# Local attention with routed experts: head pairs as block diagonals in the score and output matmuls, and routing constants laid out per partition

## The chip, the cores and the metric

The kernel runs on one core of one Trainium2 chip. The metric is the device time of one execution in microseconds (us), lower is better. Engines are named as in the profile: PE (TensorE matmuls), PEld (TensorE weight loads), DVE (VectorE), ACT (ScalarE), POOL (GpSimd), SP (SyncE, which issues DMAs here). A difference of 0.5% of this time, some 5.5 us, is about what a measurement of this kernel can tell from no change.

## The reference

Three layers follow one another on 3072 tokens of 512 numbers, all in float32: chunked local attention with eight memory keys, a mixture of eight experts with the single best expert per token, and a dense layer with an ELU.

```python
# q, k, v: [4, 8, 768, 64]; mem_k, mem_v: [4, 8, 8, 64]
for c in range(24):                       # chunks of 32 queries
    k_ctx = k[:, :, max(0, 32*c - 16):min(768, 32*c + 40)]
    k_full = concatenate([mem_k, k_ctx])  # at most 64 keys
    a = softmax(0.125 * q_c @ k_full.T)
    out_c = a @ v_full
x = out as [3072, 512]
logits = x @ w_gate + modality_bias[modality_id]
e = argmax(logits);  p = softmax(logits)[e]
x = p * (relu(x @ w1[e]) @ w2[e])         # w1[e]: [512, 1024]
h = x @ w_in                              # [512, 2048]
return elu(h) @ w_out
```

## The kernel before

The program is three blocks with a barrier between them, each with one hand-written instruction stream per engine and semaphores between the streams. The change lies in the first block, `attention_and_routing`; `experts` and `last_layer` stay as they are.

**One tile** is 128 tokens of one batch entry with all eight heads, and there are 24 of them. Heads are taken in four pairs (`PAIRS`), and the 128 tokens are four chunks of 32 (`CPT`). A chunk sees a window of 56 keys and 8 memory keys, 64 (`KEYS`) in all. The host lays q and k out with the head dimension on the partitions: the even head of a pair on partitions 0 to 63, the odd head on 64 to 127. So `score(g)` (line 296) makes 4 x 2 x 4 = 32 matmuls for a tile: 64 contraction rows, 32 stationary columns (the queries of a chunk), 64 moving columns (its keys). They write four column groups of 32 output partitions, in two PSUM banks, one for even and one for odd heads. A float32 matmul is two passes in the profile, so that 32 matmuls are 64 MATMUL and 64 LDWEIGHTS records. `outputs(g)` (line 342) does the same with the transposed probabilities as stationary operand and 65 moving columns of v, whose last column of ones yields the softmax sum.

**The order on PE** (line 367) is a software pipeline over steps s: `score(s+1)`, `turn_probs(s)` (four transposes), `turn_x(s-1)` (four transposes), `gate(s-2)` (four matmuls against the routing weights), in every sixth step `ranks`, then `outputs(s)`. PE runs this in order:

```python
score(0)
for s in range(N_TILES):
    if s + 1 < N_TILES:
        score(s + 1)
    turn_probs(s)
    ...
    outputs(s)
```

**The other engines.** DVE masks and takes row maxima and differences (`shift_scores`, line 458), sums and divides (`sums`, `divide`, lines 474 and 481), and does the routing arithmetic once per batch entry. ACT takes the exponent (`exponents`, line 388) and copies transposes out of PSUM (`copy_probsT`, `copy_xT`). POOL makes constants, then scatters token rows to the experts' regions, six indirect DMAs per batch entry. SP loads `qk_in` (768 KB a tile) and `v_win` (520 KB) into four buffers each (`NBUF`); a buffer's next load waits until `scored` or `summed` frees it (lines 241 and 244).

**At the start** ACT issues three small DMAs before its first exponent: `wg`, `mod_raw` (24 pieces of 8 bytes for every partition, line 412) and `bias_rows` (line 413). The engine's own instructions stand behind these issues in its stream.

Of the kernel before, what the change touches and what calls it, by code (L numbers as in the profile page):

```python
# [26 lines left out]
E = 8  # L27
# [29 lines left out]
QK_COLS = PAIRS * P + PAIRS * CPT * KEYS  # L57
# [49 lines left out]
def attention_and_routing(nc, io, dram, keep, w1, staging, first_staged):  # L107
# [10 lines left out]
    with ctx:  # L118
# [10 lines left out]
        qk_in = [sb(f"qk_in{j}", [P, QK_COLS]) for j in range(NBUF)]  # L129
        v_win = [sb(f"v_win{j}", [P, CPT, PAIRS, HD + 1]) for j in range(NBUF)]  # L130
        shifted = [sb(f"shifted{j}", [P, 2, PAIRS, KEYS]) for j in range(2)]
        probs = [sb(f"probs{j}", [P, PAIRS, 2, KEYS]) for j in range(2)]
        probsT = [sb(f"probsT{j}", [P, PAIRS, P]) for j in range(2)]
        row_max = [sb(f"row_max{j}", [P, 2, PAIRS]) for j in range(2)]
        row_sum = [sb(f"row_sum{j}", [P, 2, PAIRS]) for j in range(2)]
        row_inv = [sb(f"row_inv{j}", [P, 2, PAIRS]) for j in range(2)]
# [7 lines left out]
        mod_raw = sb("mod_raw", [P, N_TILES, 2], I32)  # L144
        mod = sb("mod", [P, N_TILES])
# [55 lines left out]
        SC = PAIRS * KEYS  # L201
        OC = PAIRS * (HD + 1)
        scores = [psS[j][:, :, 0:SC].rearrange("p h (r k) -> p h r k", r=PAIRS) for j in range(2)]
        outs = psO[:, :, 0:OC].rearrange("p h (r d) -> p h r d", r=PAIRS)

        lg_ps = psO[:, 0, OC:OC + TPB * E]
        rk_ps = psO[:, 1, OC:OC + TPB * E]
        n_ps = psO[:, 1, OC + TPB * E:OC + TPB * E + E]
# [15 lines left out]
        setup = sem("setup")  # L224
# [5 lines left out]
        def k_of(g):  # L230
            return qk_in[g % NBUF][:, PAIRS * P:QK_COLS].rearrange("p (r c k) -> p r c k", r=PAIRS, c=CPT)

        def q_of(g):
            return qk_in[g % NBUF][:, 0:PAIRS * P].rearrange("p (r s) -> p r s", r=PAIRS)
# [22 lines left out]
        def _(pool):  # L257
# [20 lines left out]

            def scatter(b):
# [13 lines left out]
        def _(pe):  # L293
            pe.wait_ge(pool_consts, 5)

            def score(g):

                j, use = g % NBUF, g // NBUF
                pe.wait_ge(qk_loaded[j], 16 * (use + 1))
                if g >= 2:  # L300
                    pe.wait_ge(shifted_ready, g - 1)
                q = q_of(g)
                for r in range(PAIRS):
                    for odd in range(2):
                        for c in range(CPT):
                            rows = slice(HD * odd, HD * odd + HD)
                            last = nc.tensor.matmul(scores[g % 2][CHUNK * c:CHUNK * c + CHUNK, odd, r, :],
                                                    q[rows, r, CHUNK * c:CHUNK * c + CHUNK],
                                                    k_of(g)[rows, r, c, :], start=True, stop=True)
                last.then_inc(scored, 1)  # L310

            def turn_probs(g):
# [4 lines left out]
                for r in range(PAIRS):  # L317
                    last = nc.tensor.transpose(psT[:, P * r:P * r + P], probs[g % 2][:, r, :, :].rearrange("p h k -> p (h k)"), ident[:, :])
# [68 lines left out]
        def _(act):  # L387
            def exponents(g):
# [3 lines left out]
                nc.scalar.activation(probs[g % 2][:, :, :, :].rearrange("p r h k -> p h r k"), shifted[g % 2][:, :, :, :], ACT.Exp,  # L392
# [19 lines left out]
            act.dma_start(mod_raw[:, :, :], modality.bitcast(I32).rearrange("(t p two) -> p t two", p=P, two=2)).then_inc(consts_loaded, 16)  # L412
            act.dma_start(bias_rows[:, :, :], modality_bias.partition_broadcast(P)).then_inc(consts_loaded, 16)
# [23 lines left out]
        def _(dve):  # L437

            s = Chain(dve, setup)
            s.link(nc.vector.memset(chosen[:, :, :], 0.0))  # L440
# [798 lines left out]
```

## Time and profile before

| | us |
|---|---|
| median of 3 runs | 1101.19 (1100.89 to 1106.27) |
| the profiled execution | 1100.33 |
| its span, first to last instruction | 1098.7 |
| PE busy | 1002.7 (91%) |
| PEld / DVE / ACT / POOL busy | 826.7 / 452.8 / 259.1 / 174.5 |
| mean granted TensorE clock | 0.938 |
| moved by DMA | 90.60 MB |

The span is a start of 24 us until the first output matmuls, then the 24 tiles until about 154 us, then routing tables until about 183 us, and experts and last layer until the end. Granted clock 1.00 is 2.4 GHz and 0.50 is 1.2 GHz; a value between is a stretch that holds both. An idle time whose releaser is "issue" is one in which the engine waited for nothing that the profile shows. The queue "q8 instruction" carries instructions to the engines.

### The profile page before, as it was taken

What the parts mean: (1) busy time and instruction counts of PE and PEld (TensorE: products, weight loads), DVE (VectorE), ACT (ScalarE), POOL (GpSimd) and SP (SyncE); (2) the same over time, 40 slices, a digit from 0 to 9 for tenths busy, and PEclk for the clock granted to TensorE, in tenths of its full rate; (3) what the DMA queues carried; (4) which work ended last, traced back from release to release, by engine and by line L of the source; (5) the groups of instructions that cost most, each with busy time, mean ns of one, the idle gap of its engine ahead of it and who ended that gap; (6) DMA issues with size and microseconds to landing.
All of it is one profiled execution on the core that took longest, in us unless ns stands there. A gap on an engine that the chain in (4) does not pass through costs nothing.

```text
span 1098.7 us, 19550 instructions
## 1 busy us (share of the span) xinstructions
PE 1002.7 (91%) x7466; PEld 826.7 (75%) x7467; DVE 452.8 (41%) x784; ACT 259.1 (24%) x406; POOL 174.5 (16%) x125
## 2 busy tenths in 40 slices
PE   2787872989999999999489999999999999999998
PEld 2776771778888888887378888888878888888886
DVE  2463544311222121222565455554545545555444
ACT  1331321311122112211122222222222222222221
POOL 1020222378300360000840100100010010000000
PEclk9886655999999999999699999999999999999999
DMA  6876718344411251110310110100011011000000
GB/s 237 281 279 228 269 62 281 140 143 170 181 39 38 65 175 47 38 48 19 125 39 1 39 38 1 39 30 10 1 41 39 1 39 39 1 1 33 7 1 38
DMA packets 33024, 90.60 MB, mean 82 GB/s; under 512 B 7104, under 2 KB 7104, under 8 KB 32960
## 3 DMA queue, kind: packets, MB, share of 16 engines
q1 hardware_dynamic: 15120, 46.60, 12.0%
q0 software_dynamic: 9216, 33.03, 8.9%
q10 hardware_dynamic: 8624, 10.01, 2.5%
q8 instruction: 52, 0.85, 0.3%
q14 instruction: 12, 0.10, 0.0%
HBM read 66.31 MB, written 23.33 MB: 82 GB/s over the span
## 4 chain that ended last, share of the span: by engine, by line
PE 50%; DVE 1%; DMA 0%; issue 0%; ACT 0%; POOL 0%; POOLq 0%
PE psA L1054 8%; PE psA L1055 8%; PE psR L1069 8%; PE psR L1070 8%; PE psR L1068 8%; PE psA L1056 8%; PE psG L1043 1%; DVE gx L1124 1%; DVE g L1149 0%; DMA gx<-ys,slot_all 0%; DVE gxl L1128 0%; POOL gx L1011 0%; DVE g L1146 0%; DVE g L1151 0%; DVE staging L1137 0%
## 5 line engine op out<-in xcount | busy, mean ns | idle before, releaser
L1054 PE MATMUL psA<-gxh,W 128*128 128x512 f32 x384 | 155.1, 404 | 4.7 <-DVE g L1151 3.0
L1055 PE MATMUL psA<-gxl,W 128*128 128x512 f32 x384 | 153.4, 399 | 0.0
L1056 PE MATMUL psA<-gxh,W 128*128 128x512 f32 x384 | 152.8, 398 | 0.0
L1068 PE MATMUL psR<-W,gh 128*128 128x512 f32 x384 | 152.2, 396 | 0.0
L1069 PE MATMUL psR<-W,gh 128*128 128x512 f32 x384 | 152.1, 396 | 0.0
L1070 PE MATMUL psR<-W,gl 128*128 128x512 f32 x384 | 152.0, 396 | 0.0
L1105 ACT ACTIVATE g<-g 128x512 f32<-128x512 f32 x96 | 60.7, 632 | 292.4 <-DVE g L1146 292.4
L1146 DVE TENSOR_SCALAR g<-psA 128x512 f32<-128x512 f32 x96 | 66.3, 691 | 134.0 <-PE psA L1056 133.6
L790 PE MATMUL psH<-W,xh 128*128 x216 | 88.3, 409 | 7.1 <-DVE xl L899 3.5
L1153 DVE TENSOR_TENSOR gl<-g,gh 128x512 fp32r<-128x512 f32 x96 | 66.7, 694 | 67.0 <-ACT gh L1107 67.0
L861 ACT ACTIVATE h<-psH 128x512 f32<-128x512 f32 x54 | 32.3, 598 | 246.2 <-PE psH L792 246.2
L1054 PEld LDWEIGHTS psA<-gxh,W 128*128 128x128 f32 x384 | 73.0, 190 | 22.6 <-DVE g L1151 3.4
L1107 ACT ACTIVATE gh<-g 128x512 fp32r<-128x512 f32 x96 | 60.7, 632 | 123.0 <-DVE g L1151 123.0
L1056 PEld LDWEIGHTS psA<-gxh,W 128*128 128x128 f32 x384 | 73.0, 190 | 17.4
L792 PE MATMUL psH<-W,xl 128*128 x216 | 85.8, 397 | 0.0
L1055 PEld LDWEIGHTS psA<-gxl,W 128*128 128x128 f32 x384 | 73.0, 190 | 16.9
L791 PE MATMUL psH<-W,xh 128*128 x216 | 85.7, 397 | 0.0
L1068 PEld LDWEIGHTS psR<-W,gh 128*128 128x128 f32 x384 | 72.2, 188 | 17.6
L1070 PEld LDWEIGHTS psR<-W,gl 128*128 128x128 f32 x384 | 72.2, 188 | 17.5
L1069 PEld LDWEIGHTS psR<-W,gh 128*128 128x128 f32 x384 | 72.2, 188 | 17.3
L811 PE MATMUL psY<-W,hh 128*128 x208 | 83.4, 401 | 0.0
L813 PE MATMUL psY<-W,hl 128*128 x208 | 81.3, 391 | 0.0
(156 smaller groups left out, 1293.0 us busy)
## 6 DMA issues: line engine op xcount, KB each, us to landing
qk_in<-in_qk SPq DMA_DIRECT2D x24, 768.0 KB, 6.6
v_win<-in_v SPq DMA_DIRECT2D x24, 520.0 KB, 4.6
staging<-in_moe_w POOLq DMA_DIRECT2D x10, 1024.0 KB, 5.9
rows<-xs SPq DMA_DIRECT2D x28, 256.0 KB, 2.7
ys<-y ACTq DMA_DIRECT2D x26, 256.0 KB, 2.0
out<-staging SPq DMA_DIRECT2D x24, 256.0 KB, 2.1
staging<-in_moe_w_in POOLq DMA_DIRECT2D x4, 1024.0 KB, 7.2
staging<-in_moe_w_out POOLq DMA_DIRECT2D x4, 1024.0 KB, 5.7
```

The source lines that it names most:

```text
L790: nc.tensor.matmul(psH[:, n, :], xh[j][:, kk, :], w_high, start=(kk == 0), stop=False)
L791: nc.tensor.matmul(psH[:, n, :], xh[j][:, kk, :], w_low, start=False, stop=False)
L792: last = nc.tensor.matmul(psH[:, n, :], xl[j][:, kk, :], w_high, start=False, stop=(kk == KD - 1))
L811: nc.tensor.matmul(psY[j][:, :], hh[:, kk, :], w_high, start=(kk == 0), stop=False)
L813: last = nc.tensor.matmul(psY[j][:, :], hl[:, kk, :], w_high, start=False, stop=(kk == KF - 1))
L1054: nc.tensor.matmul(psA[f % 2][:, :], w_in_at(0, kk, f), xh[j][:, kk, :], start=(kk == 0), stop=False)
L1055: nc.tensor.matmul(psA[f % 2][:, :], w_in_at(0, kk, f), xl[j][:, kk, :], start=False, stop=False)
L1056: last = nc.tensor.matmul(psA[f % 2][:, :], w_in_at(1, kk, f), xh[j][:, kk, :], start=False, stop=(kk == KD - 1))
L1068: nc.tensor.matmul(psR[t][:, :], gh[f % 4][:, rows], w_out_at(0, f), start=(f == 0), stop=False)
L1069: nc.tensor.matmul(psR[t][:, :], gh[f % 4][:, rows], w_out_at(1, f), start=False, stop=False)
L1070: last = nc.tensor.matmul(psR[t][:, :], gl[f % 4][:, rows], w_out_at(0, f), start=False, stop=(f == KF2 - 1))
L1153: nc.vector.tensor_tensor(gl[f % 4][:, :], g[:, :], gh[f % 4][:, :].bitcast(F32), ALU.subtract).then_inc(gl_ready, 1)
```

## The change

The score and output matmuls take both heads of a pair at once. The stationary operand has all 128 partitions (both heads' queries, or both heads' probabilities); the moving operand is a block diagonal of 2 x 64 or 2 x 65 columns: the even head's keys on partitions 0 to 63 with zeros under them, then the odd head's keys on partitions 64 to 127 with zeros above. So a tile has 16 score and 16 output matmuls of 32 x 128 and 32 x 130. The zeros are written once per buffer at the start, by DVE for buffers 0 and 1 and by POOL for 2 and 3; every tile's loads then fill the other halves, in two DMAs of 64 partitions each for `qk_in` and two for `v_win`. Heads lie in natural order in the scores, so that they take one PSUM bank; the routing outputs (`lg_ps`, `rk_ps`, `n_ps`) get banks of their own. The host lays `modality_id` and `modality_bias` out per partition, and ACT runs a one-element exponent (`warm`) before the first tile.

```diff
-        qk_in = [sb(f"qk_in{j}", [P, QK_COLS]) for j in range(NBUF)]
-        v_win = [sb(f"v_win{j}", [P, CPT, PAIRS, HD + 1]) for j in range(NBUF)]
+        qk_in = [sb(f"qk_in{j}", [P, K_COLS + Q_COLS + K_COLS]) for j in range(NBUF)]
+        v_win = [sb(f"v_win{j}", [P, 2, V_COLS]) for j in range(NBUF)]
...
-        psS = [pb(f"psS{j}", [P, 2, BANK]) for j in range(2)]
+        psS = [pb(f"psS{j}", [P, BANK]) for j in range(2)]
+        psG = pb("psG_", [P, BANK])
+        psK = pb("psK", [P, BANK])
...
+        def empty_halves(j):
+            return (qk_in[j][HD:P, 0:K_COLS], qk_in[j][0:HD, K_COLS + Q_COLS:2 * K_COLS + Q_COLS],
+                    v_win[j][HD:P, 0, :], v_win[j][0:HD, 1, :])
...
-                sp.dma_start(qk_in[j][:, :], qk[g]).then_inc(qk_loaded[j], 16)
+                sp.dma_start(qk_in[j][0:HD, 0:K_COLS + Q_COLS], qk[g, 0:HD]).then_inc(qk_loaded[j], 16)
+                sp.dma_start(qk_in[j][HD:P, K_COLS:2 * K_COLS + Q_COLS], qk[g, HD:P]).then_inc(qk_loaded[j], 16)
...
-                sp.dma_start(v_win[j][:, :, :, :].rearrange("p c r d -> p (c r d)"), v[g]).then_inc(v_loaded[j], 16)
+                sp.dma_start(v_win[j][0:HD, 0, :], v[g, 0:HD]).then_inc(v_loaded[j], 16)
+                sp.dma_start(v_win[j][HD:P, 1, :], v[g, HD:P]).then_inc(v_loaded[j], 16)
...
+            pool.wait_ge(pool_consts, 11)
+            for j in range(2, NBUF):
+                for n, half in enumerate(empty_halves(j)):
+                    nc.gpsimd.memset(half, 0.0).then_inc(zeros_set[1], 1)
+                    pool.wait_ge(zeros_set[1], 4 * (j - 2) + n + 1)
...
+                if g < NBUF:
+                    pe.wait_ge(zeros_set[g // 2], 4 * (g % 2 + 1))
...
                 for r in range(PAIRS):
-                    for odd in range(2):
-                        for c in range(CPT):
-                            rows = slice(HD * odd, HD * odd + HD)
-                            last = nc.tensor.matmul(scores[g % 2][CHUNK * c:CHUNK * c + CHUNK, odd, r, :],
-                                                    q[rows, r, CHUNK * c:CHUNK * c + CHUNK],
-                                                    k_of(g)[rows, r, c, :], start=True, stop=True)
+                    for c in range(CPT):
+                        last = nc.tensor.matmul(psS[g % 2][CHUNK * c:CHUNK * c + CHUNK, 2 * KEYS * r:2 * KEYS * r + 2 * KEYS],
+                                                q_of(g, r, c), k_of(g, r, c), start=True, stop=True)
...
-                    for odd in range(2):
-                        for c in range(CPT):
-                            rows = slice(KEYS * odd, KEYS * odd + KEYS)
-                            last = nc.tensor.matmul(outs[CHUNK * c:CHUNK * c + CHUNK, odd, r, :],
-                                                    probsT[g % 2][rows, r, CHUNK * c:CHUNK * c + CHUNK],
-                                                    v_win[j][rows, c, r, :], start=True, stop=True)
+                    for c in range(CPT):
+                        last = nc.tensor.matmul(psO[CHUNK * c:CHUNK * c + CHUNK, r // 2, OC * (r % 2):OC * (r % 2) + OC],
+                                                probsT[g % 2][:, r, CHUNK * c:CHUNK * c + CHUNK], v_of(g, r, c), start=True, stop=True)
...
-            act.dma_start(mod_raw[:, :, :], modality.bitcast(I32).rearrange("(t p two) -> p t two", p=P, two=2)).then_inc(consts_loaded, 16)
-            act.dma_start(bias_rows[:, :, :], modality_bias.partition_broadcast(P)).then_inc(consts_loaded, 16)
+            act.dma_start(mod_raw[:, :, :], modality.bitcast(I32).rearrange("p (t two) -> p t two", two=2)).then_inc(consts_loaded, 16)
+            act.dma_start(bias_rows[:, :, :], modality_bias[:, :, :]).then_inc(consts_loaded, 16)
+            act.wait_ge(setup, 1)
+            nc.scalar.activation(warm[:, :], warm[:, :], ACT.Exp).then_inc(warmed, 1)
...
+            s.link(nc.vector.memset(warm[:, :], 0.0))
+            for j in range(2):
+                for half in empty_halves(j):
+                    nc.vector.memset(half, 0.0).then_inc(zeros_set[0], 1)
```

The three places where the streams change, with their waits. First, PE around the step that starts with the scores of tile 4; `psS` are the scores, `psT` and `psX_` the transposes, `psO` the outputs (and, before, the routing logits). Before:

```order
28 L307 MATMUL psS<-qk_in 32x64 [waits shifted_ready,qk_loaded0]
29 L307 MATMUL psS<-qk_in 32x64 x31
30 L318 MATMUL psT<-ident,probs 128x128 [waits probsT_ready,probs_ready]
32 L327 MATMUL psX_<-ident,x 128x128 [waits xT_ready,x_ready]
34 L339 MATMUL psO<-wg,xT 128x8 [waits xT_ready]
36 L353 MATMUL psO<-v_win,probsT 32x65 [waits probsT_ready,x_ready,v_loaded3]
37 L353 MATMUL psO<-v_win,probsT 32x65 x31
```

and after:

```order
28 L329 MATMUL psS<-qk_in 32x128 [waits shifted_ready,qk_loaded0]
29 L329 MATMUL psS<-qk_in 32x128 x15
30 L339 MATMUL psT<-ident,probs 128x128 [waits probsT_ready,probs_ready]
32 L348 MATMUL psX_<-ident,x 128x128 [waits xT_ready,x_ready]
34 L360 MATMUL psG_<-wg,xT 128x8 [waits xT_ready]
36 L372 MATMUL psO<-v_win,probsT 32x130 [waits probsT_ready,x_ready,v_loaded3]
37 L372 MATMUL psO<-v_win,probsT 32x130 x15
```

Order and waits are the same; the score and output phases have half the matmuls, each with twice the moving columns.

Second, the start of DVE up to the first row maximum. Before:

```order
1 L440 MEMSET chosen 128x56
2 L441 MEMSET scan_keep 128x56 [waits setup]
3 L442 MEMSET scan_keep 128x8 [waits setup]
4 L443 MEMSET ones_row 128x8 [waits setup]
5 L462 MEMSET psS 32x2x4x16 [waits scored,setup]
```

and after:

```order
1 L460 MEMSET warm 1x1
2 L463 MEMSET qk_in 64x1024 [waits setup]
3 L463 MEMSET qk_in 64x1024
4 L463 MEMSET v_win 64x1040 x2
5 L463 MEMSET qk_in 64x1024 x2
6 L463 MEMSET v_win 64x1040 x2
7 L464 MEMSET chosen 128x56
11 L486 MEMSET psS 32x8x16 [waits scored,setup]
```

Eight memsets of 64 partitions now stand ahead of DVE's first work on scores.

Third, the start of ACT. Before:

```order
3 L412 DMA mod_raw<-in_moe_modality_id 128x24x2
4 L413 DMA bias_rows<-in_moe_modality_bias 128x16
5 L392 ACT_TABLE_LOAD
6 L392 ACTIVATE probs<-shifted 128x2x4x64 [waits shifted_ready]
```

and after:

```order
3 L430 DMA mod_raw<-in_moe_modality_id 128x48
4 L431 DMA bias_rows<-in_moe_modality_bias 128x16
5 L433 ACT_TABLE_LOAD
6 L433 ACTIVATE warm<-warm 1x1 [waits setup]
7 L410 ACTIVATE probs<-shifted 128x512 [waits shifted_ready]
```

The table load and a one-element exponent now stand ahead of the first tile's exponent, and `mod_raw` is one run of 48 words per partition.

## Rows read from the trace of the kernel before

**Rows 1.** Windows by stage: busy us, count, granted clock, DMA share, GB/s.
```profile
24.00:154.00 130.00, 107.58 (x3316) 97.92 (x3299) 64.32 (x171) 39.47 (x72) 17.63 (x18) 0.72 0.67 239
183.00:1098.70 915.70, 885.15 (x3992) 720.00 (x3991) 369.43 (x540) 213.99 (x327) 147.69 (x85) 0.98 0.15 51
```

**Rows 2.** Timeline of the start: start us, us, engine, line; in brackets idle before, releaser.
```profile
2.04 17.78 ACTq L413 DMA_DIRECT2D bias_rows<-in_moe_modality_bias  x1
...
8.90 1.19 PE L307 MATMUL psS<-qk_in 64*32 64x64 f32 x64 [2.24 <-DMA qk_in<-in_qk]
...
19.85 1.28 ACT L392 ACT_TABLE_LOAD   x1 [19.72 <-issue]
21.14 0.63 ACT L392 ACTIVATE probs<-shifted 128x512 f32<-128x512 f32 x1
21.83 0.72 PEld L318 LDWEIGHTS psT<-ident,probs 128*128 128x128 f32 x4 [11.98 <-ACT probs L392]
...
23.69 0.97 PEld L353 LDWEIGHTS psO<-v_win,probsT 64*32 64x32 f32 x64 [1.15 <-issue]
```

**Rows 3.** Timeline of one step at the high clock, weight loads on PEld.
```profile
38.42 0.72 PEld L307 LDWEIGHTS psS<-qk_in 64*32 64x32 f32 x64
...
39.23 0.42 PEld L318 LDWEIGHTS psT<-ident,probs 128*128 128x128 f32 x4
...
39.88 0.42 PEld L327 LDWEIGHTS psX_<-ident,x 128*128 128x128 f32 x4 [0.23 <-DVE x L486]
...
40.26 0.97 PEld L339 LDWEIGHTS psO<-wg,xT 128*128 128x128 f32 x8
...
41.26 0.83 PEld L353 LDWEIGHTS psO<-v_win,probsT 64*32 64x32 f32 x64
...
42.02 0.71 PEld L307 LDWEIGHTS psS<-qk_in 64*32 64x32 f32 x64
```

**Rows 4.** Timeline of one step at the low clock, and the last output matmuls.
```profile
141.23 0.95 PEld L353 LDWEIGHTS psO<-v_win,probsT 64*32 64x32 f32 x64
...
142.07 0.99 PEld L307 LDWEIGHTS psS<-qk_in 64*32 64x32 f32 x64
...
143.22 0.71 PEld L318 LDWEIGHTS psT<-ident,probs 128*128 128x128 f32 x4 [0.17 <-issue]
...
144.77 1.83 PEld L339 LDWEIGHTS psO<-wg,xT 128*128 128x128 f32 x8
...
146.63 1.09 PEld L353 LDWEIGHTS psO<-v_win,probsT 64*32 64x32 f32 x64
...
151.88 0.95 PEld L353 LDWEIGHTS psO<-v_win,probsT 64*32 64x32 f32 x64
```

**Rows 5.** Waits of PE from 24 to 154 us: us in total, times, longest.
```profile
PE psO L353 <- issue: 8.1, 6, 2.9
PE psS L307 <- issue: 7.5, 5, 3.4
PE psX_ L327 <- issue: 2.4, 2, 1.6
```

**Rows 6.** DMA queues from 24 to 154 us, then total from 5 to 15 us.
```profile
q8 instruction: 26, 0.43, 1.4%
...
DMA packets 1822, 4.05 MB, mean 405 GB/s; under 512 B 1034, under 2 KB 1034, under 8 KB 1821
```

**Rows 7.** Windows of 5 us around a gap on PE, columns as in Rows 1.
```profile
40.00:45.00 5.00, 5.00 (x164) 4.57 (x164) 3.89 (x9) 2.94 (x5) 0.00 (x0) 1.00 0.89 281
45.00:50.00 5.00, 3.12 (x134) 2.79 (x128) 1.92 (x6) 0.63 (x1) 0.00 (x0) 0.72 0.79 277
```

**Rows 8.** Groups of DVE instructions: busy us, mean ns.
```profile
L1124 DVE TENSOR_SCALAR gx<-gx,gate_all 128x512 f32<-128x512 f32 x24 | 19.1, 794 | 7.6 <-DMA gx<-ys,slot_all 7.6
...
L462 DVE MEMSET psS<- 32x128 f32 x4 | 0.7, 165 | 5.5 <-PE psS L307 5.2
L465 DVE MEMSET psS<- 32x64 f32 x4 | 0.4, 112 | 0.4
```

More of the change, by code:

```diff
@@ L56 @@
 X_BUFS = 2 * TPB
-QK_COLS = PAIRS * P + PAIRS * CPT * KEYS
+Q_COLS = PAIRS * P
+K_COLS = PAIRS * CPT * KEYS
 V_COLS = CPT * PAIRS * (HD + 1)
@@ L126, in sem @@
             return ctx.enter_context(nc.semaphore(name))
[L129 to L132 removed]
+        qk_in = [sb(f"qk_in{j}", [P, K_COLS + Q_COLS + K_COLS]) for j in range(NBUF)]
+        v_win = [sb(f"v_win{j}", [P, 2, V_COLS]) for j in range(NBUF)]
+        shifted = [sb(f"shifted{j}", [P, HEADS, KEYS]) for j in range(2)]
+        probs = [sb(f"probs{j}", [P, HEADS, KEYS]) for j in range(2)]
         probsT = [sb(f"probsT{j}", [P, PAIRS, P]) for j in range(2)]
[L134 to L136 removed]
+        row_max = [sb(f"row_max{j}", [P, HEADS]) for j in range(2)]
+        row_sum = [sb(f"row_sum{j}", [P, HEADS]) for j in range(2)]
+        row_inv = [sb(f"row_inv{j}", [P, HEADS]) for j in range(2)]
         x = sb("x", [P, X_BUFS, D])
@@ L144, in attention_and_routing @@
         mod_raw = sb("mod_raw", [P, N_TILES, 2], I32)
+        warm = sb("warm", [1, 1])
         mod = sb("mod", [P, N_TILES])
@@ L194, in attention_and_routing @@
         pad_row = sb("pad_row", [1, E], I32)
-        psS = [pb(f"psS{j}", [P, 2, BANK]) for j in range(2)]
+        psS = [pb(f"psS{j}", [P, BANK]) for j in range(2)]
         psT = pb("psT", [P, BANK])
         psX = pb("psX_", [P, BANK])
+        psG = pb("psG_", [P, BANK])
+        psK = pb("psK", [P, BANK])
         psO = pb("psO", [P, 2, BANK])
[L201 to L208, printed above, removed]
+        OC = 2 * (HD + 1)
+        scores = [psS[j][:, :].rearrange("p (h k) -> p h k", h=HEADS) for j in range(2)]
+        outs = psO[:, :, 0:2 * OC].rearrange("p b (h d) -> p b h d", h=HEADS // 2)
+        lg_ps = psG[:, 0:TPB * E]
+        rk_ps = psK[:, 0:TPB * E]
+        n_ps = psK[:, TPB * E:TPB * E + E]
         qk_loaded = [sem(f"qk_loaded{j}") for j in range(NBUF)]
@@ L223, in attention_and_routing @@
         scattered = [sem(f"scattered{n}") for n in range(X_BUFS)]
-        setup = sem("setup")
+        setup, warmed = sem("setup"), sem("warmed")
+        zeros_set = [sem(f"zeros_set{n}") for n in range(2)]
         counted, tables = sem("counted"), sem("tables")
@@ L228, in attention_and_routing, with k_of, q_of, v_of @@
         block = ctx.enter_context(nc.Block())
[L230 to L234, printed above, removed]
+        def k_of(g, r, c):
+            whole = qk_in[g % NBUF][:, :]
+            return bass.AP(whole.tensor, whole.offset + KEYS * (CPT * r + c), [whole.ap[0], [K_COLS + Q_COLS, 2], [1, KEYS]])
+        def q_of(g, r, c):
+            at = K_COLS + P * r + CHUNK * c
+            return qk_in[g % NBUF][:, at:at + CHUNK]
+        def v_of(g, r, c):
+            at = (HD + 1) * (PAIRS * c + r)
+            return v_win[g % NBUF][:, :, at:at + HD + 1]
+        def empty_halves(j):
+            return (qk_in[j][HD:P, 0:K_COLS], qk_in[j][0:HD, K_COLS + Q_COLS:2 * K_COLS + Q_COLS],
+                    v_win[j][HD:P, 0, :], v_win[j][0:HD, 1, :])
         @block.sync
@@ L317, in turn_probs @@
                 for r in range(PAIRS):
-                    last = nc.tensor.transpose(psT[:, P * r:P * r + P], probs[g % 2][:, r, :, :].rearrange("p h k -> p (h k)"), ident[:, :])
+                    last = nc.tensor.transpose(psT[:, P * r:P * r + P], probs[g % 2][:, 2 * r:2 * r + 2, :].rearrange("p h k -> p (h k)"), ident[:, :])
                 last.then_inc(probs_turned, 1)
@@ L391, in exponents @@
                     act.wait_ge(probs_turned, g - 1)
-                nc.scalar.activation(probs[g % 2][:, :, :, :].rearrange("p r h k -> p h r k"), shifted[g % 2][:, :, :, :], ACT.Exp,
+                nc.scalar.activation(probs[g % 2][:, :, :], shifted[g % 2][:, :, :], ACT.Exp,
                                      scale=SCALE).then_inc(probs_ready, 1)
@@ L461, in shift_scores @@
                 if t == 0:
-                    nc.vector.memset(scores[j2][0:CHUNK, :, :, 0:LEFT], MASKED).then_inc(masked, 1)
+                    nc.vector.memset(scores[j2][0:CHUNK, :, 0:LEFT], MASKED).then_inc(masked, 1)
                     dve.wait_ge(masked, 2 * b + 1)
                 if t == TPB - 1:
-                    nc.vector.memset(scores[j2][P - CHUNK:P, :, :, WIN - RIGHT:WIN], MASKED).then_inc(masked, 1)
+                    nc.vector.memset(scores[j2][P - CHUNK:P, :, WIN - RIGHT:WIN], MASKED).then_inc(masked, 1)
                     dve.wait_ge(masked, 2 * b + 2)
-                nc.vector.tensor_reduce(row_max[j2][:, :, :], scores[j2], AX.X, ALU.max).then_inc(max_ready, 1)
+                nc.vector.tensor_reduce(row_max[j2][:, :], scores[j2], AX.X, ALU.max).then_inc(max_ready, 1)
                 dve.wait_ge(max_ready, g + 1)
@@ L470, in shift_scores @@
                     dve.wait_ge(probs_ready, g - 1)
-                nc.vector.tensor_tensor(shifted[j2][:, :, :, :], scores[j2],
-                                        row_max[j2][:, :, :].unsqueeze(3).to_broadcast([P, 2, PAIRS, KEYS]), ALU.subtract).then_inc(shifted_ready, 1)
+                nc.vector.tensor_tensor(shifted[j2][:, :, :], scores[j2],
+                                        row_max[j2][:, :].unsqueeze(2).to_broadcast([P, HEADS, KEYS]), ALU.subtract).then_inc(shifted_ready, 1)
             def sums(g):
@@ L1229 @@
     arrays, args = {}, []
-    inputs.update(_laid_out(np, *(inputs.pop(name) for name in ("q", "k", "v", "mem_k", "mem_v"))))
+    inputs.update(_laid_out(np, *(inputs.pop(name) for name in ("q", "k", "v", "mem_k", "mem_v", "moe_modality_id", "moe_modality_bias"))))
     for name in _INS:
```

24 lines of the change are left out of this document (13 added, 11 removed).

## The prediction

> **What bounds the kernel now.** I read the windows by stage first, then the timeline of the first stage, then PE's waits in it, and last the DMA queues. From 183 us to the end PE is busy 885 of 916 us at a granted clock of 0.98, and the change touches nothing there [rows 1]. What can move lies ahead of it: 24 us of start and 130 us of tiles. In the tiles no engine is full: DVE is busy 64 of 130 us, ACT 39, the DMA engines 0.67 at 239 GB/s, where 5 to 15 us shows 405 GB/s [rows 1, 6]. PE is busy 108 of 130, at a mean clock of 0.72 [rows 1], that is 0.56 of the time at 1.2 GHz and 0.44 at 2.4.
>
> The length of a step (one pass of the tile loop) follows from that. From the first output matmuls at 23.69 to the last at 151.88 it is 128.2 us for 23 steps, 5.57 each [rows 2, 4]. At the high clock one takes 3.60 (scores at 38.42 and again at 42.02): PE works nearly without a gap, with 0.23 of waiting for x [rows 3]. At the low clock it takes 5.40 (141.23 to 146.63) [rows 4]. By the clock's shares that is 3.60 x 0.44 + 5.40 x 0.56 = 4.61. Another 18.0 us, 0.78 a step, are 13 gaps on PE whose releaser is "issue": 8.1, 7.5 and 2.4 us, up to 3.4 in one [rows 5]. No semaphore ends them. Between 24 and 154 us the instruction queue moved 26 packets, while PE and PEld made 3316 + 3299 records [rows 1, 6]: 254 records to a packet of 16.5 KB. So I read the gaps as PE waiting for its own instructions, which come by the same DMA engines as the tiles. The remaining 0.18 of a step I put to routing.
>
> Gaps and clock hang together: from 40 to 45 us PE was busy throughout at 1.00; in the next 5 us it was busy 3.12, and the clock came to 0.72 [rows 7]. So a gap costs twice.
>
> **The start.** ACT issues `bias_rows` at 2.04, and the issue holds it for 17.78 us, until 19.85; then come the table load (1.28) and the first exponent at 21.14, though its input had been ready since DVE's first tile; PE waited 11.98 us for it [rows 2]. With one run of 48 words per partition instead of 24 pieces, and no broadcast, I expect all three issues to be over by about 3 us; the warm exponent takes the table load out of the chain. What is late next is DVE with its eight memsets. Two memsets give 165 ns for 128 elements and 112 for 64 [rows 8], so 0.83 ns an element and 59 ns fixed: 0.91 us for 1024, 7.3 for eight, from about 1.2 to 8.5. The bounds are 8 x 0.11 (no growth with size) and 8 x 1.59 (twice the 794 ns of a 512-element operation in SBUF [rows 8]). I take 0.91, as it comes from the same operation. The second tile's scores wait for all eight, and also for their data, which came at 8.90 [rows 2]; so the memsets are hidden behind the loads by 0.4 us, and at 1.59 each they would cost 5 us. DVE's four small memsets and first tile then end near 11.1, the exponent starts there instead of at 21.14, and with the same 2.55 us on to the outputs [rows 2] these start at 13.6: **10.0 us earlier**. POOL's eight memsets, priced alike, are over by some 13 us; the half that tile 2 needs is ready near 9, ahead of its scores. If that cover failed, it would cost the difference, 1 or 2 us.
>
> **The step.** Scores and outputs have 32 passes each instead of 64, over 128 and 130 columns. No row shows 32 x 128 in four column groups. The nearest rows are passes that load 128 columns: four transposes take 0.42 at the high clock and 0.71 at the low, eight gate loads 0.97 and 1.83 [rows 3, 4]. With four column groups side by side, 32 passes are eight in a row: 0.84 to 0.97 at the high clock, 1.42 to 1.83 at the low. I take 0.90 and 1.75, nearer to the gate's. Now it is 0.72 for scores at the high clock, and 0.99 and 0.95 at the low. At the high clock the 64 pairs take 11 ns each and at the low 15, a ratio of 1.37 for a clock of one half, so the array isn't what paces them there; half the instructions over twice the columns become a matter of columns. The step at the high clock becomes 3.60 + 0.18 + 0.20 - 0.18 = 3.80 (the longer scores hide most of the wait for x), at the low clock 5.40 + 0.76 + 0.80 = 6.96. **By itself the new shape is slower at either clock.** TensorEngine Tiling in the Trainium skill (Tiling Modes, Theoretical Speedup) speaks against it too: a contraction of 64 rows may run as two independent row tiles, up to twice as fast, which this change gives up. By it each phase would double, an estimate of 1.44 for 0.72; the row of 11 ns a pair says that the speed of two row tiles isn't reached now. It has its rival below.
>
> What pays for it are instructions. Per step PE and PEld have 128 + 128 + 32 = 288 records now and 64 + 64 + 32 = 160 then, so a packet lasts 1.6 steps, at 3.80 some 6 us, instead of 0.88 steps, 3.2 us. If each packet costs what it does now, the gaps are 0.78 x 160/288 = 0.43 a step; with twice the time in which to bring one, less. I take 0.30 (bounds 0 and 0.78). Runtime: NRT & Kernel Launch in the Trainium skill (Instruction fetch mechanics) says that 256 instructions come at a time, and that this is hidden behind issue. With the first the trace agrees (254 a packet); by the second the gaps would be something else, which is a rival below.
>
> The clock follows the gaps. With fewer gaps, and matmuls that fill 1.8 of 3.8 us with columns where 1.5 of 3.6 are filled with short passes, I expect PE to hold 1.00 save after some gaps: 8% of the steps at the low clock (bounds 0 and 56%). So 3.80 x 0.92 + 6.96 x 0.08 = 4.05, and with 0.30 and 0.18 it is **4.5 a step**, 104 us for 23 instead of 128.2: **24.7 us less**. The loads allow that: 31 MB in 130 us are 239 x 130 / 23 = 1.35 MB a step, 3.3 us at 405 GB/s.
>
> What else changes costs nothing while that holds: SP's two more issues a tile stand behind the same two waits, on a queue with no other work; DVE and ACT do the same element counts, in fewer pieces, and DVE has slack (64 of 130 us busy; 4.5 a step against 2.8 of work). With steps of 3.8 DVE would be the next to be late, in the routing steps.
>
> **The tail.** The last gates ran at the low clock, 1.83 against 0.97 for eight loads [rows 3, 4]. At the high clock it is some 2 us shorter; I take **1.5**. Tables and experts then start earlier by the whole sum.
>
> **The sum.** 10.0 + 24.7 + 1.5 = 36.2 off the profiled execution's 1100.33 (0.9 under the median): **1064**. With 3.9 a step it is 1050, with 5.0 it is 1076.
>
> **Rivals.**
> - *The gaps aren't instruction supply*, but some pause that comes with every step: 0.78 stays, the step is 5.0, the time 1076. For it: no row ties a packet to one gap. Against: no semaphore ends them, and they come in all four phases.
> - *The clock still falls after gaps*, with 30% of the steps low: 4.75 + 0.5 = 5.25 a step, 120.7 us: 1082.
> - *The clock stays where it is or lower* (ends on the other side). Each low step costs 3.16 us more than a high one, against 1.80 now. At 56% low a step is 5.57 + 0.43 + 0.18 = 6.2, and the time 1104; with all steps low it is 7.4, and 1132. The point from which it decides is some 50% low, where a step is 6.0 and eats up the start's 10 us. Against: longer matmul phases and fewer gaps both favour the high clock.
> - *The phases double*, as if the array paced them now too: 1.44 and 1.52 at the high clock, a step of 4.9 there, 5.5 with low steps, gaps and routing: 1087. Against: the ratio of 1.37 between the clocks.
> - *The change doesn't do what it says on the array*: full-height passes in four column groups run one after another. 32 x 0.11 is 3.4 a phase, a step 8.8, the time about 1165. Against: now 64 pairs take 0.72, so several run side by side.
>
> **How the numbers follow.** The forecast (1050 to 1076) has 0.58, gaps that stay 0.10, a part at the low clock 0.12, doubled phases 0.04, a clock as now or lower 0.11, serial columns or half-height loads that are slow 0.05. Range: 1050 to 1090 leaves out the last two and a little at either end. A measurement tells some 0.5% (5.5 us) from no change. Faster: 0.58 + 0.10 + 0.12 + 0.04 = 0.84; the clock's rival is split between no change 0.05 and slower 0.06, with the last case slower 0.11.
>
> **What would show it.** Right: first outputs near 13.6 us, no long issue on ACT, MATMUL records of 0.9 us per phase, some 15 instruction packets up to the last outputs, "issue" gaps under 8 us in sum, a granted clock above 0.9 in the tiles. Wrong: steps of 6 us or more at 0.5, phases of 3 us, or gaps as many as now.

## The result and the profile after

| | before | after | predicted |
|---|---|---|---|
| median, us (4 runs each) | 1103.12 | 1089.61 (1082.65 to 1093.02) | 1064 (1050 to 1090) |
| after / before, 95% interval | | 0.9888 [0.9849, 0.9926] | 0.967 |
| profiled execution, its span | 1100.33, 1098.7 | 1093.02, 1091.4 | |
| first outputs, last outputs, us | 23.69, 151.88 | 16.91, 141.97 | 13.6, 118 |
| a step (23 between the two) | 5.57 | 5.44 | 4.5 |
| experts' first transposes, us | 182.8 | 170.7 | 147 |

The change is faster by 1.1%, a third of what was forecast. That the median still lies inside the stated range, 0.4 us from its upper end, is luck: what put it there is a rival that the range left out. (The 118 and 147 are the prediction's terms added up: 13.6 + 104, and 182.8 - 36.2.) The two traces say where the gain went: the start gave 6.8 us of 10.0, the steps 3.1 of 24.7, the tail 2.2 (30.9 from the last outputs to the experts before, 28.7 after). The experts then took 4.8 us more in this execution, the slowest of the four; its granted clock was 0.93 between 200 and 250 us.

So it is the steps. Windows of the kernel after, with the columns of [rows 1]:

```profile
5.00:10.00 5.00, 1.94 (x32) 1.51 (x32) 3.92 (x5) 0.00 (x0) 4.71 (x6) 1.00 1.04 227
10.00:15.00 5.00, 1.82 (x32) 1.51 (x32) 2.44 (x8) 0.63 (x1) 2.06 (x3) 1.00 1.03 237
15.00:20.00 5.00, 4.22 (x64) 3.52 (x64) 3.77 (x11) 1.12 (x2) 0.00 (x0) 1.00 1.02 231
...
50.00:55.00 5.00, 3.33 (x75) 2.79 (x73) 1.82 (x5) 1.53 (x3) 0.00 (x0) 1.00 1.05 238
...
80.00:85.00 5.00, 5.00 (x73) 4.54 (x69) 2.39 (x5) 1.71 (x3) 0.45 (x1) 0.65 1.02 413
...
24.00:154.00 130.00, 104.65 (x1766) 93.07 (x1766) 67.24 (x191) 38.04 (x70) 19.83 (x21) 0.86 0.91 248
```

and two of the kernel before:

```profile
5.00:10.00 5.00, 2.27 (x128) 1.91 (x128) 1.55 (x3) 0.00 (x0) 0.00 (x0) 1.00 1.05 409
10.00:15.00 5.00, 0.09 (x6) 0.00 (x0) 1.38 (x2) 0.00 (x0) 0.00 (x0) 1.00 1.03 402
```

The last two columns are the ones to read: the share of time in which the DMA engines were busy, and GB/s. Both kernels show full engines there, but the kernel after moves some 235 GB/s where the kernel before moved 405. Nor does the stream of loads pause: in every window of 5 us from 5 to 130 us the share is 1.01 or more, and SP's queue, which carries the loads, moved 1.02 to 1.32 MB. The windows with more GB/s hold POOL's scatters as well. From 80 to 85 us, beside a scatter, SP's queue moved 1.15 MB on 56% of the engines' time; from 50 to 55 us, alone, it moved 1.17 MB on 102%. So the loads were hardly faster with the engines to themselves. In the tiles the share went from 0.67 [rows 1] to 0.91. The clock rose (0.86 for 0.72), and PE is busy as long (105 of 130 us) with half the records. The issues of the loads in both pages (line and engine, count, KB each, median us from issue to landing), first before, then after:

```profile
qk_in<-in_qk SPq DMA_DIRECT2D x24, 768.0 KB, 6.6
```

```profile
qk_in<-in_qk SPq DMA_DIRECT2D x48, 384.0 KB, 12.7
v_win<-in_v SPq DMA_DIRECT2D x48, 260.0 KB, 11.2
```

Half the bytes take twice the time. 24 tiles of 1288 KB are 31.7 MB; at 235 GB/s that is 135 us, and the last outputs come at 142. PE's waits from 0 to 160 us (us in total, times, longest) have the loads at their head:

```profile
PE psS L329 <- DMA qk_in<-in_qk: 21.2, 10, 7.4
PE psS L329 <- issue: 5.6, 3, 2.5
...
PE psX_ L348 <- issue: 0.7, 1, 0.7
PE psG_ L360 <- issue: 0.7, 1, 0.7
PE psO L372 <- issue: 0.6, 1, 0.6
```

Of the 21.2 us, 11.2 lie ahead of the first outputs and 9.9 in the loop, where PE also loses time at the low clock between such waits. That the loads set the pace is read from their stream, which doesn't stop, and not from the size of these waits.

The gaps with the releaser "issue" are down to 7.6 us (before, over the same stretch, 20.2: the 18.0 of [rows 5] and one of 2.2 ahead of it). The start, in the order of time:

```profile
2.03 0.45 ACTq L431 DMA_DIRECT2D bias_rows<-in_moe_modality_bias  x1
...
7.43 1.94 PE L329 MATMUL psS<-qk_in 128*32 128x128 f32 x32 [7.43 <-DMA qk_in<-in_qk]
...
9.67 0.93 DVE L463 MEMSET v_win<- 64x1040 f32 x1 [0.27 <-issue]
...
12.86 0.63 ACT L410 ACTIVATE probs<-shifted 128x512 f32<-128x512 f32 x1 [8.85 <-DVE shifted L495]
13.18 1.93 PE L329 MATMUL psS<-qk_in 128*32 128x128 f32 x32 [3.81 <-DMA qk_in<-in_qk]
...
16.91 1.53 PEld L372 LDWEIGHTS psO<-v_win,probsT 128*32 128x32 f32 x32 [1.15 <-issue]
```

ACT's issue is short, as forecast. A memset takes the 0.91 to 0.93 that was forecast, but 0.27 us pass ahead of each, so that the eighth ends at 10.6 and not at 8.5. The second tile's scores come at 13.18, and it is the load that ends their wait, where before they came at 8.90 [rows 2].

### The profile page after: what moved, and what is told of

Its sections match the earlier page's. It is cut to its first block, busy times and chain, and to the rows that moved or that the text cites. A ratio compares the mean times of both kernels' runs of the same rounds, so it can differ in the third digit from the quotient of the medians.

```text
span 1091.4 us, 16546 instructions
## 1 busy us (share of the span) xinstructions
PE 1005.6 (92%) x5930; PEld 823.9 (75%) x5931; DVE 460.2 (42%) x793; ACT 258.8 (24%) x407; POOL 182.1 (17%) x133
## 4 chain that ended last, share of the span: by engine, by line
PE 50%; DVE 1%; DMA 0%; issue 0%; ACT 0%; POOL 0%; POOLq 0%
PE psA L1078 8%; PE psA L1079 8%; PE psR L1093 8%; PE psA L1080 8%; PE psR L1092 8%; PE psR L1094 8%; PE psG L1067 1%; DVE gx L1148 1%; DVE g L1173 0%; DMA gx<-ys,slot_all 0%; DVE gxl L1152 0%; POOL gx L1035 0%; DVE g L1170 0%; DVE g L1175 0%; DVE staging L1161 0%
## 5 line engine op out<-in xcount | busy, mean ns | idle before, releaser
L814 PE MATMUL psH<-W,xh 128*128 x216 | 89.8, 416 | 7.0 <-DVE xl L923 3.5
L815 PE MATMUL psH<-W,xh 128*128 x216 | 86.4, 400 | 0.0
## 6 DMA issues: line engine op xcount, KB each, us to landing
v_win<-in_v SPq DMA_DIRECT2D x48, 260.0 KB, 11.2
```

The source lines that it names most:

```text
L814: nc.tensor.matmul(psH[:, n, :], xh[j][:, kk, :], w_high, start=(kk == 0), stop=False)
L815: nc.tensor.matmul(psH[:, n, :], xh[j][:, kk, :], w_low, start=False, stop=False)
```

## The experiments

The theory after the result (**H**): a load into 64 partitions that lie together moves some 235 GB/s, though all engines are busy with it; everything else in the prediction's step stands. Rivals: **N**, it is the number of loads or their issues on SP; **C**, something else in the changed kernel is slow; and for the part of the step that the loads now hide, that the gaps on PE aren't instruction supply. The baseline ran beside each group of experiments; its medians were 1100.5 to 1101.3.

### The height of a load, in the kernel before

e1 cuts each load of the kernel before in two by height, e2 in two by columns, e9 in two by every second partition. Of each pair of lines only the one for qk is shown, and the semaphore counts at the ends of lines are left out (in the cuts of e3 to e5 too):

```diff
- sp.dma_start(qk_in[j][:, :], qk[g])
e1
+ sp.dma_start(qk_in[j][0:HD, :], qk[g, 0:HD])
+ sp.dma_start(qk_in[j][HD:P, :], qk[g, HD:P])
e2
+ sp.dma_start(qk_in[j][:, 0:mid], qk[g, :, 0:mid])
+ sp.dma_start(qk_in[j][:, mid:QK_COLS], qk[g, :, mid:QK_COLS])
e9
+ sp.dma_start(qk_in[j][0:P:2, :], qk[g, 0:P:2])
+ sp.dma_start(qk_in[j][1:P:2, :], qk[g, 1:P:2])
```

> The kernel before with each of its two loads a tile cut in two by height (partitions 0 to 63, then 64 to 127), same bytes, same columns, same matmuls. Theory H (a load over 64 partitions keeps the DMA engines full at some 235 GB/s): DMA share above 0.9 at 230 to 245 GB/s in the tiles, waits of the scores for qk_in, 1.35 MB a tile become 5.7 us, and the time rises by 5 to 20 us. Rival N (it is the number of loads and their issues on SP, not the height): the same as experiment e2, whatever that is. Rival C (the loads of the changed kernel were slow for another reason, such as its other tensors or the memsets): 400 GB/s can still be seen early in the span, and the time stays within 0.3% of before.

> The kernel before with each of its two loads a tile cut in two by columns: as many loads and issues as in the changed kernel, all over 128 partitions. Theory H: 400 GB/s still seen between 5 and 15 us, DMA share near 0.67 over the tiles, the time within 0.3% of before (issues on SP cost nothing there). Rival N: the rate falls to some 235 GB/s here too, share above 0.9, and the time rises as in e1.

> The twin of e1: the kernel before with each load cut in two loads of 64 rows, but into every second partition instead of a contiguous half. (The source rows alternate too; bytes, issues and matmuls are the same, and the result is.) Theory H in the form that the path into a contiguous half is what is full: near 400 GB/s between 10 and 20 us, and a time within 0.5% of before, as in e2, where e1 was 2.8% slower. Rival, that 64 rows a load are too few wherever they lie: 215 to 235 GB/s and some 1130 us, as e1.

| | us | ratio to before | step |
|---|---|---|---|
| e1, contiguous halves | 1132.03 | 1.0276 [1.0252, 1.0299] | 7.13 |
| e2, halves of the columns | 1102.19 | 1.0007 [0.9987, 1.0027] | 5.97 |
| e9, alternate partitions | 1101.04 | 1.0019 [0.9985, 1.0054] | 5.87 |

Windows of e1, then of e9:

```profile
10.00:15.00 5.00, 1.09 (x64) 0.85 (x64) 1.55 (x3) 0.63 (x1) 0.00 (x0) 1.00 1.05 215
15.00:20.00 5.00, 3.07 (x129) 2.53 (x132) 1.38 (x2) 1.12 (x2) 0.00 (x0) 1.00 1.05 233
```

```profile
10.00:15.00 5.00, 3.71 (x157) 3.02 (x158) 1.38 (x2) 1.49 (x3) 0.00 (x0) 1.00 1.02 390
15.00:20.00 5.00, 2.00 (x46) 1.35 (x42) 0.71 (x3) 0.60 (x1) 0.00 (x0) 1.00 1.01 413
```

The same kernel, as many loads, the same bytes, 64 rows each, the engines full in all four windows: up to 233 GB/s into a half, 390 and 413 into every second partition. H holds; N falls by e2 (328 to 393 GB/s between 5 and 20 us) and e9, and C by e1, which has nothing of the change but the height. It is not the 64 rows either, but where they lie. In e9 the source rows alternate too; e5 below reads its source as the changed kernel does, alternates in SBUF alone and is as fast, so it is the place in SBUF that counts. SBUF — State Buffer in the Trainium skill (Door 1: The DMA port swizzle) gives a mechanism: a transfer is as fast as the number of ports that its partitions reach, and 0 to 63 reach half of them. The rates of e1 and e9 agree with that, as by the page's table every second partition reaches all; no run looks at the ports themselves. The same page (Can I just issue two DMAs to hit both halves?) holds that only one transfer spanning all 128 partitions reaches all ports. That is too narrow: the loads of e9 have 64 rows each and ran at 413 GB/s.

e1 also became slower by more (31 us) than expected (5 to 20): its gaps on PE with the releaser "issue" grew to 36.4 us as well, and with them its loads had pauses (a share of 0.88 at 218 GB/s from 24 to 154 us, where above 0.9 at 230 to 245 was expected). Why the slower loads bring more gaps was not tried.

### The height of a load, in the changed kernel

e3 loads both heads' rows in one transfer into the even heads' columns:

```diff
- sp.dma_start(qk_in[j][0:HD, 0:K_COLS + Q_COLS], qk[g, 0:HD])
- sp.dma_start(qk_in[j][HD:P, K_COLS:2 * K_COLS + Q_COLS], qk[g, HD:P])
+ sp.dma_start(qk_in[j][:, 0:K_COLS + Q_COLS], qk[g])
...
- sp.dma_start(v_win[j][0:HD, 0, :], v[g, 0:HD])
- sp.dma_start(v_win[j][HD:P, 1, :], v[g, HD:P])
+ sp.dma_start(v_win[j][:, 0, :], v[g])
```

> The changed kernel with one load over 128 partitions for each tensor, into the columns of the even heads; the odd heads' blocks stay zero, so their scores and outputs are left out of the result (every matmul is still made), and two of four memsets per buffer fall away. The bytes loaded are the same. Theory H: 400 GB/s early, no waits of the scores for qk_in after the first, the tile loop at some 4.2 to 4.6 us a step and the end of the outputs near 110 us; the time, if the experts' stretch stays as long, some 25 to 30 us under the changed kernel, near 1060. Rival N, or a loop that instruction gaps or the clock hold back: steps stay above 5.2 us and the time within 8 us of the changed kernel's.

The loop did what H expects: 402 and 420 GB/s between 5 and 15 us, one wait for qk_in of 2.2 us, 4.18 us a step, last outputs at 109.49 (32 us earlier). The time did not: 1082.66, 0.9842 [0.9813, 0.9870]. Behind the loop one wait had grown; PE's waits from 175 us on, of e3 and of the kernel after:

```profile
PE psH L811 <- POOL W L744: 29.1, 1, 29.1
```

```profile
PE psH L814 <- POOL W L747: 3.0, 1, 3.0
```

With the odd heads left out, tokens go to other experts, so this stretch and the total time can't be compared; that the routing makes the wait was not tried by itself, but e5, which routes as the reference does, doesn't have it (1.4 us).

e4 keeps the halves and issues the upper ones from ACT's queue, ACT waiting for the buffer as SP does:

```diff
- sp.dma_start(qk_in[j][HD:P, K_COLS:2 * K_COLS + Q_COLS], qk[g, HD:P])
+ act.dma_start(qk_in[j][HD:P, K_COLS:2 * K_COLS + Q_COLS], qk[g, HD:P])
```

> The changed kernel with the upper halves (odd heads) loaded from ACT's queue, so that a lower and an upper half can move at once; same loads, same bytes, same result. Theory H in the form that the path into a half of the partitions is what is full: two halves at once reach some 400 GB/s, the waits for qk_in go, and the time falls by 20 to 30 us, to some 1060. Theory H in the form that the engines are as slow for each such load whatever moves beside it: 235 GB/s stays, and the time is within 5 us of the changed kernel's, or slower, as ACT issues 0.6 us apiece between its copies. Rival N: no gain either.

1100.45, 0.9997 [0.9972, 1.0021]: the change's gain is gone. Windows of e4, and what DVE waited for:

```profile
10.00:15.00 5.00, 2.73 (x36) 2.22 (x36) 3.15 (x10) 0.63 (x1) 2.07 (x3) 1.00 1.02 307
15.00:20.00 5.00, 4.22 (x68) 3.62 (x67) 0.68 (x1) 1.12 (x2) 0.00 (x0) 1.00 1.02 311
...
40.00:45.00 5.00, 5.00 (x108) 4.53 (x100) 3.47 (x9) 1.83 (x4) 0.00 (x0) 1.00 1.00 212
```

```profile
28.66 0.18 DVE L489 CAST mod<-mod_raw 128x24 f32<-128x24 int32 x1 [12.97 <-DMA bias_rows<-in_moe_modality_bias]
```

Two halves from two queues reached 311 GB/s, more than one queue's 235 and less than 405; in the loop, where ACT issues its half between copies, it is 212 to 263 from 35 to 60 us. The routing constants now stand behind eight halves on ACT's queue and hold DVE for 13 us; how much of the loss is which was not taken apart. Neither form of H was met; as a cure it fails.

e5 lets every load reach over the whole height: even heads on even partitions, odd heads on odd ones. A matmul sums over the partitions, so the order of the rows is free as long as both operands have the same. The zeros are written over all partitions, so the first load into a buffer waits for them, and the exponents are written in the order of the partitions:

```diff
- sp.dma_start(qk_in[j][0:HD, 0:K_COLS + Q_COLS], qk[g, 0:HD])
- sp.dma_start(qk_in[j][HD:P, K_COLS:2 * K_COLS + Q_COLS], qk[g, HD:P])
+ sp.dma_start(qk_in[j][0:P:2, 0:K_COLS + Q_COLS], qk[g, 0:HD])
+ sp.dma_start(qk_in[j][1:P:2, K_COLS:2 * K_COLS + Q_COLS], qk[g, HD:P])
...
+ sp.wait_ge(zeros_set[g // 2], 4 * (g % 2) + 2)
...
- probs[g % 2][:, :, :], shifted[g % 2][:, :, :]
+ probs[g % 2][:, :, :].rearrange("p h k -> p (h k)").rearrange("p (r k h) -> p r h k", r=PAIRS, h=2),
+ shifted[g % 2][:, :, :].rearrange("p (r h) k -> p r h k", h=2)
```

> The changed kernel with the even heads' K, Q and V on even partitions and the odd heads' on odd ones, so that each load still has 64 rows but they lie over the whole height; the zeros are written over the full height and the first loads of a buffer wait for them; the exponents are written so that the transposed probabilities have the same order. Same matmul shapes, same number of loads and bytes, same result. Theory H in the form that the path into a contiguous half is what is full: some 400 GB/s early, hardly a wait for qk_in, steps of 4.1 to 4.6 us, the end of the outputs 25 to 32 us earlier than in the changed kernel, the time 1055 to 1066. Theory H in the form that 64 rows a load are too few wherever they lie: still some 235 GB/s and a time within 5 us of the changed kernel's or some us more, for the later first loads. A rival for the end: the experts take a gain back, as in e3, where one wait for W grew from 3 to 29 us; then the outputs end early and the time is still near 1083.

**1061.26 us, 0.9653 [0.9620, 0.9687]**: the version that beats both kernels, and within 3 us of the time forecast for the change. Its windows and part of its timeline:

```profile
20.00:25.00 5.00, 4.66 (x89) 4.20 (x86) 3.41 (x7) 2.36 (x5) 0.00 (x0) 1.00 1.02 418
24.00:100.00 76.00, 72.17 (x1464) 65.42 (x1462) 50.78 (x135) 33.07 (x59) 11.80 (x12) 1.00 0.98 367
```

```profile
16.18 1.53 PEld L374 LDWEIGHTS psO<-v_win,probsT 128*32 128x32 f32 x32 [1.15 <-issue]
...
25.43 0.82 PEld L374 LDWEIGHTS psO<-v_win,probsT 128*32 128x32 f32 x32
26.23 0.89 PEld L331 LDWEIGHTS psS<-qk_in 128*32 128x32 f32 x32
...
29.16 0.82 PEld L374 LDWEIGHTS psO<-v_win,probsT 128*32 128x32 f32 x32
...
112.78 1.50 PEld L374 LDWEIGHTS psO<-v_win,probsT 128*32 128x32 f32 x32
```

418 GB/s, no wait for qk_in after the second tile's, a clock of 1.00 from 24 to 100 us. A step is 3.73 us (25.43 to 29.16) where nothing stops it, and 4.20 over all 23.

### The number of instructions

e7 and e8 add one-column matmuls to e5, 32 or 16 ahead of the scores and as many ahead of the outputs; what they write is overwritten:

```diff
+ for n in range(32):
+     at = CHUNK * (n % CPT)
+     nc.tensor.matmul(bank[at:at + 1, 0:1], ident[:, 0:1], ident[:, 0:1], start=True, stop=True)
```

> As e5, with 32 more one-column matmuls ahead of the scores and 32 ahead of the outputs of each tile (their results are overwritten): 288 records a step for PE as in the kernel before, for 160. If the gaps with the releaser issue are instruction supply: 26 to 29 instruction packets up to the last outputs instead of 15, such gaps 15 to 25 us in sum instead of under 8, the clock in the tiles below 0.85, and the time well over e5's, by more than 64 x 23 x some 15 ns = 22 us. Rival (the gaps come with the shape or with late loads): packets as many, but gaps as in e5 and the clock above 0.9; the time over e5's by the matmuls' own 15 to 25 us only.

> As e7 with half of its added matmuls: 16 calls ahead of the scores and 16 ahead of the outputs. e7 was sized wrongly: each call leaves two MATMUL and two weight-load records, so its step had 416 records, not the 288 that its expectation named; these 32 calls make the 288 of the kernel before. If the gaps with the releaser issue follow the number of instructions: 52 instruction packets as in the kernel before, such gaps 15 to 25 us up to the last outputs (e7 had 36.6 with 416 records, e5 some 2.8 with 160), a granted clock of 0.7 to 0.8 in the tiles, and 25 to 45 us more than e5. Rival (the gaps come with the shape of 64-row passes): gaps under 8 us, a clock above 0.85 and a time within 15 us of e5, for the matmuls' own columns.

| | records a step | step | gaps "issue" to the last outputs | packets in the whole run | us |
|---|---|---|---|---|---|
| e5 | 160 | 4.20 | 2.8 | 40 | 1061.26 |
| e8 | 288 | 5.95 | 22.3 | 52 | 1102.85, 1.0020 [0.9984, 1.0056] |
| before | 288 | 5.57 | 20.2 | 52 | 1103.12 |
| e7 | 416 | 8.26 | 36.6 | 64 | 1153.85, 1.0490 [1.0440, 1.0540] |

PE's waits of e8 from 0 to 160 us, those with the releaser "issue":

```profile
PE psS L337 <- issue: 6.7, 4, 2.6
PE psS L326 <- issue: 5.2, 3, 4.4
PE psO L326 <- issue: 3.2, 3, 1.4
PE psX_ L356 <- issue: 3.0, 2, 2.0
PE psT L347 <- issue: 2.2, 1, 2.2
PE psO L381 <- issue: 2.0, 1, 2.0
```

e8 has the new shape, the early start and the fast loads, and with the old number of instructions it is as slow as the kernel before. So the gaps follow the number of instructions and not the shape, and all runs agree: 1.7 to 7.6 us in the five with 160 records a step, 20.2 to 36.4 in the six with 288. The number alone doesn't set their size; the loads have a part in it, as e1 has the 36.4. Of the 40 us (1.75 x 23) that e8's loop takes over e5's, 19.5 are gaps. Its clock missed the expectation (0.93 between 24 and 100 us, not 0.7 to 0.8; the kernel before has 0.81 there with fewer gaps, so gaps alone don't set the clock) and still was under e5's 1.00; how the other 20 divide between the clock and the added matmuls' own time was not taken apart.

That PE waits in these gaps for a packet of instructions is not shown. In the traces of the kernel before, e1, e2, e6, e7, e8 and e9 there are 73 gaps of 1 us or more between 20 us and the last outputs. A packet of the queue "q8 instruction" was moving during 46 of them; with the packets shifted in time against the gaps it is 42 or 43 on average, so they meet about as often by chance. Runtime: NRT & Kernel Launch in the Trainium skill (Instruction fetch mechanics) holds that bringing instructions is mostly hidden; e8's 22.3 us would speak against that only if its gaps are such waits.

### The routing constants

e6 puts the constants' new layout and the early exponent into the kernel before, e10 takes them out of e5:

```diff
...
- act.dma_start(bias_rows[:, :, :], modality_bias.partition_broadcast(P)).then_inc(consts_loaded, 16)
+ act.dma_start(bias_rows[:, :, :], modality_bias[:, :, :]).then_inc(consts_loaded, 16)
+ act.wait_ge(setup, 1)
+ nc.scalar.activation(warm[:, :], warm[:, :], ACT.Exp).then_inc(warmed, 1)
```

> The kernel before with only the routing constants' new layout and the early exponent. My step for the start: ACT is free by about 3 us, exponents of tile 0 follow DVE's first tile at once, the first outputs come near 11.5 us instead of 23.69, and the time falls by 10 to 12 us, to some 1090. Rival: the start's gain is lost on the way, since tiles then wait for loads or packets: the first outputs are early, but the time falls by less than 4 us. If the start gives all of the changed kernel's gain, its time is at or under the changed kernel's, and the block diagonals with their half-height loads gave nothing.

> e5 with the old layout of the routing constants and no early exponent. In the kernel before the new layout alone gave 4 us of the 11.5 that it took off the start (e6), since waits for instructions and a lower clock came in their place. If in the new shape PE's own work sets the steps, nothing takes the start's gain back: the first outputs come at 23 to 25 us instead of 16.2 and the time is 6 to 9 us over e5's. Rival: the loads run ahead meanwhile and the steps after them are shorter, as in the kernel before: less than 3 us over e5's.

e6 took 1097.46, 0.9974 [0.9945, 1.0002], 3.8 us less in the medians where 10 to 12 were expected; e10 1062.93, 0.9657 [0.9605, 0.9708], 1.7 over e5, which their ranges don't tell apart. Of e6 (its profiled execution took 1103.03, 5.6 over its median, so the account below is of a late one), first and last outputs, then its clock in the tiles, then PE's waits with the releaser "issue" from 0 to 200 us:

```profile
12.15 0.97 PEld L354 LDWEIGHTS psO<-v_win,probsT 64*32 64x32 f32 x64 [1.15 <-issue]
...
153.40 0.95 PEld L354 LDWEIGHTS psO<-v_win,probsT 64*32 64x32 f32 x64
```

```profile
24.00:154.00 130.00, 107.05 (x3036) 99.54 (x3037) 60.02 (x160) 37.57 (x68) 17.29 (x18) 0.67 0.63 217
```

```profile
PE psS L308 <- issue: 14.0, 6, 4.5
...
PE psO L354 <- issue: 5.7, 4, 2.0
PE psX_ L328 <- issue: 4.5, 2, 3.7
...
PE psT L319 <- issue: 2.4, 1, 2.4
```

Against the kernel before, the outputs start 11.5 us earlier and end 1.5 us later. Gaps of 26.6 us for 20.2 take back 6.4; a clock of 0.67 for 0.72 is 0.66 of the steps at 1.2 GHz for 0.56, by the prediction's 1.80 a low step another 4 (an estimate): some 10.5 of the 13. e2 and e9 show the same without the new layout: there the issue of `bias_rows` held ACT for 6.75 and 3.66 us, the outputs began at 13.11 and 13.48, ended at 150.33 and 148.56 (151.88 in the kernel before), and the time stayed. e10, with the old layout, was not delayed either: its outputs began at 17.53 and not at the 23 to 25 us expected, so it doesn't tell what the start is worth in the new shape. The issue that had held ACT for 17.78 us [rows 2]:

```profile
2.01 2.21 ACTq L434 DMA_DIRECT2D bias_rows<-in_moe_modality_bias  x1
```

## Why the prediction was wrong, step by step

**The step that failed** is "The loads allow that: [...] 1.35 MB a step, 3.3 us at 405 GB/s." The 405 of [rows 6] was measured on loads over 128 partitions, and the change makes every load one of 64. At 235 GB/s (the kernel after; up to 233 in e1) 1.35 MB take 5.7 us, more than the 4.5 of PE's step. So the DMA engines had no pause, the loads set the pace, and the loop ran at 5.44 (less than 5.7, as the first loads were in before the first outputs); with the same loads on alternate partitions (e5) it ran at 4.20. Slow half-height loads stood among the rivals, with the serial columns, at 0.05 and without a price of their own; 5.7 a step would have given 1092 by the prediction's terms (1064 + 1.2 x 23). As a cost of the edit, they had been costed only by their issues.

**The new shape's durations** were right, a little high: 0.82 and 0.89 us of weight loads per phase at the high clock (0.90 forecast), 1.50 at the low (1.75), a step of 3.73 (3.80). One term of the 3.80 was misread: the 0.20 for the outputs has no row, as [rows 3] has 0.83 for them now, or 0.76 until the next phase, so 0.90 is 0.07 to 0.14 more. Slower than [rows 3] per step, as forecast, and no doubled phases.

**The gaps** were right in size: 7.6 us in the kernel after and 2.8 in e5 (0.30 x 23 = 6.9 forecast), and e7 and e8 show that they follow the number of instructions. The rival of a pause that comes with every step falls. The prediction's reason, that PE waits for packets of instructions, stays open.

**The clock** was right where nothing else stops PE (1.00 in e5 from 24 to 100 us; over 0.9 forecast). In the kernel after it was 0.87 over the same stretch, with its waits for loads between the phases.

**The step as a whole**: 4.20 in e5 against 4.5 (3.9 to 5.0).

**The start** was early by 6.8 instead of 10.0 us: 0.27 us ahead of each memset, and data that came late. Its worth was a second error: the sum took it as full gain. In the old shape 11.5 us at the start were worth 0.26% of the time (e6; by its interval from 0.55% to nothing), as gaps and clock took them back. What the start is worth in the new shape no run shows.

**The tail** gave 2.2 in the kernel after (1.5 forecast) and nothing in e5, where the clock was 0.50 behind the last outputs, from 113 to 118 us. **SP's two more issues** cost nothing, as said: e2 has them too, at 1.0007.

In e5 the terms come out as -7.5 for the start, -31.6 for the steps, +0.4 for the tail and -2.6 for the experts, 41.3 off the span where 36.2 were forecast. So e5's time comes near the forecast in part because a start and a tail that gave less were made up by steps and experts that gave more.

## What to carry to other kernels

A rate read from a trace belongs to the shape of the transfers that made it: when an edit changes which partitions a load covers, the whole stream is to be priced again, and a share of 1.0 at half the GB/s is the sign to look for. Where data must go into halves of the partitions, rows that alternate keep the full rate. On a loop of many small matmuls, count PE's instructions before the columns: here 128 records more a step, of one-column matmuls, cost 1.75 us, 0.85 of it in gaps. And time won ahead of such a loop need not come out behind it: in the kernel before the outputs began 11.5 us earlier, and the median fell by 3.8 (e6).

## What was not expected of the hardware

- 64 rows in alternate partitions load at 390 to 413 GB/s (e9), in a contiguous half at 215 to 233 (e1), the engines being busy 1.01 to 1.05 in both.
- The 17.78 us that the issue of `bias_rows` held ACT [rows 2] don't come from its broadcast, or from the 24 pieces of `mod_raw` ahead of it, alone: the same issue held ACT 6.75 (e2), 3.66 (e9) and 3.61 us (e1) where only the loads on SP's queue were others, and 2.21 in e10, whose loads also wait for the zeros. What holds it was not settled.
- Issues of loads of 64 rows on SP took 0.58 to 0.60 us at the start of the kernel after and 0.58 to 0.73 on alternate partitions (e9); those over 128 partitions took 0.39 to 0.53 with twice the bytes (the kernel before) and 0.40 to 0.56 with as many (e2).
